# Second mixture: the second matrix product by seven block products instead of eight

**Trace summary.** The page is one execution under the profiler, slowest core; times in us unless marked ns, Lnnn a source line. Parts: engine busy times, 40 slices in busy tenths (PEclk is TensorE's granted clock), DMA queues, the critical chain, the costliest instruction groups (busy, mean ns, idle before and its releaser), DMA issues.

```text
span 746.8 us, 11269 instructions
## 1 busy us (share of the span) xinstructions
PE 735.7 (99%) x4182; PEld 648.2 (87%) x4182; DVE 462.6 (62%) x923; ACT 325.8 (44%) x586; POOL 88.0 (12%) x123
## 2 busy tenths in 40 slices
PE   8999999999999999999999999999999999999996
PEld 4999997688888889989899898998989989889895
DVE  6776776999999876544743752654574275365342
ACT  4666655589888534214221340431432234143130
POOL 4101000217246500000000000000000000000203
PEclk9999999999999999999999999999999999999999
DMA  9879951599996110300110020030011012000102
GB/s 157 171 182 274 255 167 44 210 386 380 372 303 121 49 44 1 113 0 1 57 57 0 10 105 1 1 112 0 0 60 53 0 32 81 0 1 0 56 28 84
DMA packets 85970, 74.12 MB, mean 99 GB/s; under 512 B 52642, under 2 KB 58788, under 8 KB 85924
## 3 DMA queue, kind: packets, MB, share of 16 engines
q1 hardware_dynamic: 81924, 64.97, 28.6%
q0 software_dynamic: 3456, 8.43, 4.2%
q10 hardware_dynamic: 544, 0.13, 0.1%
HBM read 67.19 MB, written 6.33 MB: 98 GB/s over the span
## 4 chain that ended last, share of the span: by engine, by line
PE 95%; DVE 2%; issue 1%; ACT 1%; DMA 0%; POOLq 0%; POOL 0%; DVEq 0%; SPq 0%
PE ps L2210 34%; PE ps L2176 31%; PE ps L2070 12%; PE ps L1869 3%; PE ps L1878 3%; PE ps L1894 3%; PE ps L1893 2%; PE ps L1843 2%; PE ps L1912 1%; PE ps L2043 1%; PE ps L1902 1%; DMA nn_i<-in_n_local 0%; PE ps L2037 0%; PE ps L2197 0%; PE ps L2119 0%
## 5 line engine op out<-in xcount | busy, mean ns | idle before, releaser
L2176 PE MATMUL ps<-xs,w1s 128*128 128x384 f32 x1344 | 237.1, 335 | 0.4 <-DVE xs_f L1711 0.4
L2176 PEld LDWEIGHTS ps<-xs,w1s 128*128 128x128 f32 x1344 | 233.7, 188 | 2.7 <-DVE xs_f L1711 0.7
L2210 PE MATMUL ps<-w2s,h_hi 128*128 128x512 f32 x760 | 234.5, 390 | 0.0
L2210 PEld LDWEIGHTS ps<-w2s,h_hi 128*128 128x128 f32 x760 | 142.2, 188 | 28.9
L2210 PE MATMUL ps<-w2s,h_lo 128*128 128x512 f32 x380 | 148.2, 390 | 0.0
L1760 DVE SCALAR_TENSOR_TENSOR X<-ps,prn,X 128x512 f32<-128x512 f32 x84 | 63.0, 750 | 121.8 <-PE ps L2210 121.3
L1122 ACT ACTIVATE shared<-ps 128x384 f32<-128x384 f32 x94 | 45.2, 488 | 183.3 <-PE ps L2176 183.3
L1728 DVE TENSOR_TENSOR shared<-ps,shared 128x384 f32<-128x384 f32 x96 | 52.2, 556 | 91.4 <-ACT shared L1122 68.1
L2210 PEld LDWEIGHTS ps<-w2s,h_lo 128*128 128x128 f32 x380 | 71.3, 188 | 14.9
L903 POOL DMA_INDIRECT out<-X,dst_i x12 | 11.6, 968 | 477.7 <-DVE X L1760 477.7
L1125 ACT ACTIVATE h_hi<-shared 128x384 fp32r<-128x384 f32 x96 | 49.7, 525 | 36.2 <-DVE shared L1728 36.2
(11 more groups left out here) (200 smaller groups left out, 846.9 us busy)
## 6 DMA issues: line engine op xcount, KB each, us to landing
ring<-in_moe_w SPq DMA_DIRECT2D x24, 1024.0 KB, 15.6
raw<-in_moe_w SPq DMA_DIRECT2D x16, 1024.0 KB, 5.0
shared<-in_moe_w SPq DMA_DIRECT2D x8, 1024.0 KB, 15.1
X<-in_v SPq DMA_DIRECT2D x16, 192.0 KB, 2.8
ys_d<-X SPq DMA_DIRECT2D x8, 384.0 KB, 3.3
X<-in_k SPq DMA_DIRECT2D x14, 192.0 KB, 4.1
shared<-in_q SPq DMA_DIRECT2D x14, 192.0 KB, 4.3
X<-in_v SPq DMA_DIRECT2D x16, 96.0 KB, 2.7
```

Source lines behind the costliest of these rows:

```text
L2176: mm = pe.matmul(out_, w1s[:, wp, WI[name], c, f * P:(f + 1) * P], xs[:, 3 * b:3 * b + 3, xp, XI[name], c, :], start=(not onto and x == 0 ...
L2210: mm = pe.matmul(ps[:, 6 + k % 2, :], h_, w2s[:, wp, c, :], start=(x == 0 and c == 0), stop=(x == 2 and c == 3))
```

**Old kernel.**

| what | value |
|---|---|
| time, median of 3 (lowest, highest) | 747.67 us (747.61, 748.16) |
| span of the profiled execution | 746.8 us |
| PE busy | 735.7 us (99%), 4182 matmuls |
| DVE busy | 462.6 us (62%) |
| ACT busy | 325.8 us (44%) |
| POOL busy | 88.0 us (12%) |
| first product of the mixture, line 2176: matmuls, idle before them | 1344, 0.4 us |
| second product, line 2210: matmuls, idle before them | 1140, 0.0 us |
| chain of waits: share of line 2210, of line 2176 | 34%, 31% |
| load of 1 MB of raw weights, issue to landing, median of 16 | 5.0 us |
| granted clock of TensorE | full in all 40 slices |

**Reference program.**

```python
def _moe2_ref(x, domain_probs, w1, w2):      # x 1536x512, w1 4x512x1024, w2 4x1024x512
    p = domain_probs / (domain_probs.sum(-1, keepdims=True) + 1e-09)
    out = np.zeros((N, D), dtype=np.float32)
    for e in range(E):
        h = np.maximum(x @ w1[e], 0.0)
        out += p[:, e:e + 1] * (h @ w2[e])
    return out.astype(np.float32)
```

**Patch.** From the second half-expert on (14 of the 16 steps), the second product is also made of seven block products. The hidden layer of a step is four blocks (two hidden halves c of 256 by two groups of three token tiles), w2 four blocks of 256 by 256. Each of the seven products is 3 token tiles by 6 matmuls (three split products, two halves of 128) of 256 columns, 126 matmuls a step; partial results of five of them grow in PSUM banks and VectorE adds them to X, 21 additions of 256 columns a step. Sums of hidden blocks are made by VectorE and GpSimd, sums of w2 and w1 blocks by GpSimd, high parts by ScalarE; low parts by VectorE, and some by GpSimd. The order of the first product's blocks becomes P1, P2, P6, P7, P5, P4, P3. One raw weight buffer serves w1 and w2 in turn where there were two.

```diff
+        w2h = over_at("w2h", [P, 7, 2, 256], F32R, SHARED_AT + 4 * 15360)
+        w2l = over_at("w2l", [P, 3, 2, 256], F32R, SHARED_AT + 4 * 18944)
+        t2l = over_at("t2l", [P, 4, 2, 256], F32R, RAW_AT + 4 * 2048)
+        t2f = at(raw0[:, :, :].rearrange("p a b -> p (a b)"), 2048, (4, 2, 256), "")
+        SLOT_AT = [AREA_AT, AREA_AT + 4 * 1536, AREA_AT + 4 * 3072, SHARED_AT + 4 * TMP_AT]
+        slot_hi = [over_at(f"slot_hi{j}", [P, 2, HT], F32R, SLOT_AT[j]) for j in range(4)]
+        slot_lo = [over_at(f"slot_lo{j}", [P, 2, HT], F32R, SLOT_AT[j] + 4 * 768) for j in range(4)]
+        slot_f = [None] + [at(area, 1536 * j + 768, (2, HT), "") for j in (1, 2)] + [at(shared, TMP_AT + 768, (2, HT), "")]
+        c11 = at(shared, TMP_AT + 1536, (2, HT), "")
+        c21 = at(shared, TMP_AT + 2304, (2, HT), "")
+        c22 = slot_f[1]
...
+        NEXT = ("P1", "P2", "P6", "P7", "P5", "P4", "P3")
+        SECOND = ("P1", "P7", "P6", "P2", "P5", "P4", "P3")
+        SLOT = {"P1": 0, "P7": 2, "P6": 3, "P2": 0, "P5": 2, "P4": 1, "P3": 3}
+        BLOCK = {"P1": 0, "P2": 1, "P3": 2, "P5": 3, "P7": 4, "P6": 5, "P4": 6}
+        HIGH = {"P1": 1, "P4": 2, "P7": 3, "P6": 4, "P2": 5, "P5": 6, "P3": 7}
+        LOW = {"P1": 1, "P7": 2, "P6": 3, "P2": 4, "P5": 5, "P4": 1, "P3": 2}
+        SUM_BANK = (2, 6, 7)
+        SIDE_BANK = (3, 4, 5)
...
@@ sync: loads @@
+            sp.wait_ge(w1_lo, 4)
+            load_raw1(1)
             for u in range(1, NU):
-                sp.wait_ge(w1_lo, 4 * u)
-                load_raw1(u)
-                sp.wait_ge(w2_lo, 2 * u)
-                load_raw2(u)
+                if u == 1:
+                    sp.wait_ge(w1_lo, 8)
+                    sp.wait_ge(w2_lo, 2)
+                else:
+                    sp.wait_ge(t_made, 8 * u)
+                    sp.wait_ge(direct_lo, 4 * (u - 1))
+                sp.dma_start(raw1, m2w2_rows[u // 2][u % 2]).then_inc(raw1_ld, 16)
+                if u + 1 < NU:
+                    sp.wait_ge(t_made, 8 * u + 4)
+                    sp.wait_ge(direct_lo, 4 * u - 2)
+                    sp.dma_start(raw1, m2w1_rows[(u + 1) // 2][(u + 1) % 2]).then_inc(raw1_ld, 16)
             sp.wait_ge(out_st, 16 * NT)
...
@@ gpsimd @@
+            def second_weights(u):
+                t1, t3, t2, t4 = (t2f[:, j, :, :] for j in range(4))
+                pool.wait_ge(prod, 28 * u + 1)
+                pool.wait_ge(raw1_ld, 32 * u + 16)
+                pool.tensor_tensor(t1, b12, b11, ALU.subtract).then_inc(t_made, 1)
+                pool.tensor_tensor(t3, b12, b22, ALU.subtract).then_inc(t_made, 1)
+                pool.wait_ge(t_made, 8 * u + 1)
+                pool.tensor_tensor(t2, b22, t1, ALU.subtract).then_inc(t_made, 1)
+                pool.wait_ge(t_made, 8 * u + 3)
+                pool.tensor_tensor(t4, b21, t2, ALU.subtract).then_inc(t_made, 1)
+                pool.wait_ge(w2_hi, 4 * u - 1)
+                pool.tensor_tensor(w2l[:, 0:2, :, :].rearrange("p a k d -> p (a k) d"), left,
+                                   w2h[:, 0:2, :, :].rearrange("p a k d -> p (a k) d").bitcast(F32), ALU.subtract).then_inc(direct_lo, 1)
+                pool.wait_ge(w2_hi, 4 * u)
+                pool.tensor_tensor(w2l[:, 2, :, :], b22, w2h[:, 2, :, :].bitcast(F32), ALU.subtract).then_inc(direct_lo, 1)
+            def first_sums(u):
+                t1, t2, t3, t4 = (w1f[:, 1, 3 + j, :, :] for j in range(4))
+                pool.wait_ge(prod, 28 * u)
+                pool.wait_ge(raw1_ld, 32 * u)
+                pool.tensor_tensor(t1, b12, b11, ALU.subtract).then_inc(t_made, 1)
+                pool.wait_ge(t_made, 8 * u - 3)
+                pool.tensor_tensor(t2, b22, t1, ALU.subtract).then_inc(t_made, 1)
+                pool.tensor_tensor(t3, b22, b12, ALU.subtract).then_inc(t_made, 1)
+                pool.wait_ge(t_made, 8 * u - 2)
+                pool.tensor_tensor(t4, b21, t2, ALU.subtract).then_inc(t_made, 1)
+            def first_low(u):
+                pool.wait_ge(w1_hi, 3 * u + 3)
+                pool.tensor_tensor(w1s[:, 1, 0:2, :, :].rearrange("p a k f -> p (a k) f"), left,
+                                   w1s[:, 0, 0:2, :, :].rearrange("p a k f -> p (a k) f").bitcast(F32), ALU.subtract).then_inc(direct_lo, 1)
+                pool.wait_ge(w1_hi, 3 * u + 5)
+                pool.tensor_tensor(w1s[:, 1, 2, :, :], b22, w1s[:, 0, 2, :, :].bitcast(F32), ALU.subtract).then_inc(direct_lo, 1)
+            def scatter_tile(b, j, count):
+                t = token_tile(b, j)
+                pool.wait_ge(acc_done, NT + count)
+                pool.indirect_dma_start(out, bass.IndirectOffsetOnAxis(dst_i[:, t:t + 1], 0), X[:, t, :], None).then_inc(out_st, 16)
+            for u in range(1, NU):
+                for b in range(2):
+                    n = 2 * (u - 1) + b
+                    if b == 0:
+                        second_weights(u)
+                    elif u + 1 == NU:
+                        for j in range(6):
+                            scatter_tile(0, j, 21 * n)
+                    pool.wait_ge(relus, 2 * n + 2)
+                    pool.tensor_tensor(slot_f[3], c22, c11, ALU.subtract).then_inc(d_s1, 1)
+                    pool.wait_ge(hd_hi, hi_count(0, 1, n, "P4"))
+                    pool.tensor_tensor(slot_lo[1][:, :, :], c22, slot_hi[1][:, :, :].bitcast(F32), ALU.subtract).then_inc(pool_lo, 1)
+                    pool.wait_ge(hd_lo, lo_count(0, 1, n, "P1"))
+                    pool.wait_ge(s_new, 3 * n + 2)
+                    pool.tensor_tensor(c11, slot_f[3], c11, ALU.add).then_inc(d_s1, 1)
+                    if b and u + 1 < NU:
+                        first_sums(u + 1)
+                    pool.wait_ge(hd_hi, hi_count(0, 1, n, "P3"))
+                    pool.tensor_tensor(slot_lo[3][:, :, :], c21, slot_hi[3][:, :, :].bitcast(F32), ALU.subtract).then_inc(pool_lo, 1)
+                    if b and u + 1 < NU:
+                        first_low(u + 1)
+            for j in (3, 4, 5, 0, 1, 2):
+                k = j % 3
+                scatter_tile(1, LOCAL.index(j), 21 * (2 * NU - 3) + (16 if j >= 3 else 19) + k)
...
@@ scalar @@
+            def later_step(m, half, b, last):
+                for f in range(2):
+                    act.wait_ge(hd_lo, by_new(m, half, b, 5, 16))
+                    act.wait_ge(prod, by_step(m, half, b, 14, 1 + f))
+                    act.activation(c11[:, f, :], ps[:, f, 0:HT], ACT.Copy).then_inc(copied, 1)
+                if b == 0:
+                    act.wait_ge(raw1_ld, by_next(m, half, 32, 48))
+                    act.activation(w2h[:, 0:2, :, :].rearrange("p a k d -> p (a k) d"), raw1[:, :, 0:256], ACT.Copy).then_inc(w2_hi, 1)
+                    act.activation(w2h[:, 2, :, :], raw1[:, 2:4, 256:512], ACT.Copy).then_inc(w2_hi, 1)
+                act.wait_ge(added, by_step(m, half, b, 6, 2))
+                act.activation(c11, c11, ACT.Relu).then_inc(relus, 1)
+                act.wait_ge(relus, by_new(m, half, b, 2, 1))
+                act.activation(slot_hi[0][:, :, :], c11, ACT.Copy).then_inc(hd_hi, 1)
+                for f in range(2):
+                    wait(act, pool_lo, by_new(m, half, b, 2, 0))
+                    act.wait_ge(prod, by_step(m, half, b, 14, 5 + f))
+                    act.activation(c21[:, f, :], ps[:, f, 0:HT], ACT.Copy).then_inc(copied, 1)
+                if b == 0:
+                    act.wait_ge(t_made, by_next(m, half, 8, 10))
+                    act.activation(w2h[:, 3:5, :, :].rearrange("p a k d -> p (a k d)"),
+                                   t2f[:, 0:2, :, :].rearrange("p a k d -> p (a k d)"), ACT.Copy).then_inc(w2_hi, 1)
+                for f in range(2):
+                    act.wait_ge(prod, by_step(m, half, b, 14, 7 + f))
+                    act.activation(c22[:, f, :], ps[:, 4 + f, 0:HT], ACT.Copy).then_inc(copied, 1)
+                if b == 0:
+                    act.wait_ge(t_made, by_next(m, half, 8, 12))
+                    act.activation(w2h[:, 5:7, :, :].rearrange("p a k d -> p (a k d)"),
+                                   t2f[:, 2:4, :, :].rearrange("p a k d -> p (a k d)"), ACT.Copy).then_inc(w2_hi, 1)
+                act.wait_ge(added, by_step(m, half, b, 6, 4))
+                act.activation(c22, c22, ACT.Relu).then_inc(relus, 1)
+                act.wait_ge(relus, by_new(m, half, b, 2, 2))
+                act.activation(slot_hi[1][:, :, :], c22, ACT.Copy).then_inc(hd_hi, 1)
+                act.wait_ge(s_new, by_new(m, half, b, 3, 1))
+                act.activation(slot_hi[2][:, :, :], slot_f[2], ACT.Copy).then_inc(hd_hi, 1)
+                act.wait_ge(s_new, by_new(m, half, b, 3, 2))
+                act.activation(slot_hi[3][:, :, :], slot_f[3], ACT.Copy).then_inc(hd_hi, 1)
+                act.wait_ge(s_new, by_new(m, half, b, 3, 3))
+                act.wait_ge(m2y, multiplied(m, half, b, 3))
+                act.activation(slot_hi[0][:, :, :], ps[:, 0:2, 0:HT], ACT.Relu).then_inc(hd_hi, 1)
```

(215 more changed lines are left out.)

101 lines of the change are left out of this document (50 added, 51 removed).

**Outcome.** Run time went up by 10.3%.

The changed kernel took 824.89 us (median of 4, 823.37 to 826.02) against 747.70 us: 1.103 times the time before, 95% interval 1.101 to 1.104. It is 77 us slower. The forecast was 737.7 us.

A forecast was written before the change was run, and what follows sets the result against it. Only PE was taken to bound the kernel in the second mixture. 16.4 us saved less some 6.4 us gave 10 us, 737.7 us; range 730.5 to 750, chance 0.78 of faster by over 0.2%.

The forecast's parts named there:

- what PE saves: Second product: 126 matmuls of 256 columns at 120.5 ns, 15.2 us; 1.18 us saved a step, 16.4 us in 14 steps.
- VectorE's load: Second mixture, with additions to X, block sums and low parts: some 22 of 30 us, not full.
- The 0.43 us put for an addition to X: VectorE's 21 additions of 256 columns a step: estimated 0.43 us each, 9 us a step for 4.5.
- the low part of the hidden sum for product P7: Before the second product: ready about when PE wants it, some 2.6 us after the first products end.
- The strongest rival: GpSimd at half rate, its chain exceeding a step, PE waiting over 2 us in most: about 755 us; slower: chance 0.17.
- the first step of each half-expert: w2 loads late through the one raw buffer: 1 to 1.5 us of waiting in each of seven steps, little in others.

**Why the prediction was wrong.**

The forecast was 737.7 us, 10 us faster; measured 824.89, 77 us slower.

**Right: what PE saves.** The saving of PE's work rests on the cost of one matmul. From 227 ns at 512 columns and 174 ns at 384, I had estimated 120.5 ns at 256 and 16.4 us in 14 steps. The matmuls took 120 ns, and with GpSimd nearly silent and PE's loop written out PE's busy time was 720.0 us, where 735.7 - 16.4 = 719.3. That kernel, which leaves values out, took 742.2 us, under the 748.6 us of the kernel before. VectorE's load was right too: 22 us a step forecast, 22.5 us measured in that kernel. (The 0.43 us put for an addition to X doesn't follow from its rows: a straight line through 750 ns at 512 and 560 ns at 384 columns, of two different operations, gives 0.37. Measured 0.48.)

**Wrong, and the main cause: GpSimd and VectorE side by side were priced as if each ran alone.** The forecast gave VectorE 22 of 30 us and GpSimd 15 us a step, called neither full, and had the low part of the hidden sum for product P7 ready about when PE wants it. In this kernel VectorE and GpSimd lock each other out: a VectorE operation with both inputs in SBUF ended only 0.82 us after the GpSimd operation that ran when it began. VectorE's sum of 768 columns took 2.58 us beside GpSimd and 0.95 us without it. The chain up to P7's low part grew by some 3 us a step (three operations of 1.38, 2.58 and 1.82 us on average for 0.95 us each), PE waited 2.8 us for the low part in each second step of a half-expert, 5.2 to 5.4 us in four of the seven first steps and 2.8 to 3.7 us in the other three, 50.1 us in all. Cutting GpSimd's work there to a few columns (same VectorE, ScalarE and PE instructions) took the time from 824.9 to 754.0 us, 71 of the 77 us. With all work kept and only one GpSimd operation (the low part for product P4) moved behind GpSimd's second hidden sum, it was 806.0 us, and the one VectorE operation that it had overlapped fell from 2.58 to 0.95 us. The Trainium skill, page "SBUF — State Buffer", section "SBUF: two separate sides", says that a VectorE operation with two SBUF inputs and a GpSimd operation hold the shared port pair as an exclusive lock and that the other fully blocks. The trace agrees: VectorE's operations end 0.82 us after GpSimd's, and the one with a PSUM input took its 0.96 us beside a GpSimd operation.

**The strongest rival was sized at a tenth of its price.** It named GpSimd "sharing with VectorE" at half rate, so that GpSimd's chain exceeds a step, with PE waiting over 2 us in most steps: 755 us, 7 us slower. Waits of that size came, but by another way: GpSimd was busy 19 us a step, far under one, and VectorE was the engine held up before each of PE's waits. It also left out what follows a wait: behind those of 2.8 us PE soon runs at half the clock (213 ns for 120), back at full some 4 us after the wait, and for longer behind those of 5 us. In all PE lost 59.1 us more without work (50.1 of them by these waits, 6.9 at the loop turns) and 34.4 us by the clock; 7.2 of the 34.4 went when the loop was written out.

**Mis-sized: the first step of each half-expert.** The late load through the one raw buffer and what follows it was put at 1 to 1.5 us a step. (Seven such steps are 7 to 10.5 us, but the sum took off 6.4; by its own terms it gives 738.3 to 741.8 us.) PE waited 5.2 to 5.4 us there in four of the seven (3.7 in the first, 2.8 in the two behind a loop turn), but little of that was the load: with GpSimd's operations cut, and its first sum behind the load starting 4.7 us into the step (3.4 in the changed kernel), about 1.0 us stayed. With the loop written out as well, all seven steps had 0.7 to 1.0 us, 6.7 us in all: without the lock the term was about right. GpSimd's low part of w2 took 2.96 us (2.41 for one of that size alone), and VectorE's low parts of w2's sums 1.83 us (1.22 for one of that size alone), which fits the same lock.

**Not seen at all: PE's loop.** At each of the two loop turns (the jump back to the start of the body for the next expert) of the changed kernel PE stopped twice, 1.3 us and 1.9 to 2.3 us, and ran at a low clock after it. Written out, the loop gave back 7 us (817.9), and 11.8 us when GpSimd was silent (754.0 to 742.2), since in the full kernel part of it hides a longer wait for VectorE. The kernel before had a PE loop over the same experts, 4 steps of 156 matmuls in its body, and no such gap; now the body has 4 steps of 210. Two things could make the gaps, the number of instructions or the load of w2 that now runs at the turn. The load ran at the same place without a gap once the loop was written out. And the traces point to the instructions: the kernel before fetched no 16 KB block of instructions after 484.7 us on the queue whose count changes with PE's loop alone (48 against 42), with its two loop turns at about 493 and 617 us, while the changed kernel fetched them to its end, two and three of them within 6.5 us around a turn (at 520.9 and 524.5, at 665.2, 667.6 and 671.2 us), with the second gap ending 2.2 and 2.5 us after the last of these began. So the longer body is probably fetched anew at each turn. This is read from the traces; no run had the loop with a shorter body or without the load.

**Open.** The kernel with all work, the lock avoided and the load early was not built. With the sums moved to VectorE the time was 803.5 us: the operations took 0.95 us each, but PE's other waits (for ScalarE's copies behind a later load, 8.0 us, and at the loop turns, 10.2 us), with the low clock behind them, took most of it back. How GpSimd's low parts of the weights, 16 us (754.0 against 770.1 us), divide between the lock and the later load is open too.

**What to carry to other kernels.**

Work moved to GpSimd is not off VectorE's path where both run operations with two inputs in SBUF: price every such pair that overlaps in time at the sum of both, and put GpSimd's operations where VectorE reads PSUM or idles. Adding up busy time doesn't show this: 22 of 30 us and 15 of 30 us looked like room on both. A chain that is "ready just in time" with durations of operations running alone has no slack. A tensor engine that never waited has a second price for its first waits, the clock behind them: here 34 us for the clock beside 59 us without work. And a loop body that grows is worth a glance at the instruction queue's row in the page.

**What was unexpected of the hardware.**

- The turns are exact. Beside a GpSimd operation a VectorE operation of 768 columns took 1.38, 2.58 or 1.82 us by how much of GpSimd's was left, and without it 0.95 us. GpSimd is held as well: 2.57 us for about 1.85.
- Waits of 1.0 us left the clock at full, 2.4 GHz (mean 0.998 over the run with seven of them); one of 2.8 us did not: the mean was 0.62 in the 4.5 us behind it, most of them at 1.2 GHz. The length of one wait doesn't decide alone: behind a single wait of 2.2 us (the sums on VectorE) the clock stayed at full, while behind waits of 0.95 and 1.24 us with 0.7 us of matmuls between them (only the hidden-block work cut) it was 0.50 over the next 1.6 us.
- 256-column fp32r matmuls with new weights each time ran at 120 ns, as the line through 384 and 512 columns has it.
- PE's loop turns stopped the engine twice each with nothing in the profile to wait for, 6.9 us in all in the changed kernel and 10.9 us with P4's low part late.
